# Attention with plain queries, score products per head, and another place and order for the split x pieces

**Profile.** The page is one execution under the profiler, slowest core; times in us unless marked ns, Lnnn a source line. Parts: engine busy times, 40 slices in busy tenths (PEclk is TensorE's granted clock), DMA queues, the critical chain, the costliest instruction groups (busy, mean ns, idle before and its releaser), DMA issues.

```text
span 2065.3 us, 39735 instructions
## 1 busy us (share of the span) xinstructions
PE 1946.0 (94%) x14808; PEld 1924.2 (93%) x14808; DVE 1592.9 (77%) x2355; ACT 891.3 (43%) x1675; POOL 645.1 (31%) x516
## 2 busy tenths in 40 slices
PE   6655899999988999999999999999999999999998
PEld 5554899999988999999999999999999999999998
DVE  4644878778787778987887887887887888788785
ACT  5544565656554534333343333334343243333324
POOL 4522222233322234333223223223332322323310
PEclk9867999999999999999999999999999999999999
DMA  8765866666687657676666767666665766667553
GB/s 194 182 167 214 294 205 204 205 202 224 215 287 274 202 193 249 207 237 210 216 213 217 227 188 237 219 208 212 217 230 186 238 219 209 210 218 229 185 188 98
DMA packets 141868, 440.44 MB, mean 213 GB/s; under 512 B 31856, under 2 KB 31856, under 8 KB 141680
## 3 DMA queue, kind: packets, MB, share of 16 engines
q1 hardware_dynamic: 141680, 437.92, 65.6%
HBM read 400.05 MB, written 37.82 MB: 212 GB/s over the span
## 4 chain that ended last, share of the span: by engine, by line
PE 82%; DVE 7%; issue 5%; DMA 3%; ACT 2%; POOL 1%; SPq 1%; ACTq 0%; DVEq 0%; POOLq 0%
PE ps L1157 26%; PE ps L1155 26%; PE ps L1159 26%; DMA x_store<-pbx 2%; PE ps L1119 1%; PE ps L1133 1%; DVE yacc L943 1%; DMA scratch<-q_dram 1%; DVE ss L852 1%; DVE hb L880 1%; PE ps L1143 1%; ACT ss L678 1%; DVE hb L916 1%; DVE pbx L815 1%; DVE hb L859 1%
## 5 line engine op out<-in xcount | busy, mean ns | idle before, releaser
L1155 PE MATMUL ps<-ss,w2t 128*128 128x288 f32 x2240 | 665.1, 297 | 15.2 <-DVE yacc L943 15.1
L1155 PE MATMUL ps<-xs,w1t 128*128 128x288 f32 x2240 | 662.9, 296 | 15.4 <-DVE hb L916 6.1
L1157 PE MATMUL ps<-ss,w2t 128*128 128x288 f32 x2240 | 668.3, 298 | 0.0
L1159 PE MATMUL ps<-ss,w2t 128*128 128x288 f32 x2240 | 666.1, 297 | 0.0
L1157 PE MATMUL ps<-xs,w1t 128*128 128x288 f32 x2240 | 662.8, 296 | 0.0
L1159 PE MATMUL ps<-xs,w1t 128*128 128x288 f32 x2240 | 662.1, 296 | 0.0
L678 ACT ACTIVATE ss<-hb 128x576 fp32r<-128x576 f32 x560 | 371.9, 682 | 647.0 <-DVE hb L923 383.0
L943 DVE TENSOR_TENSOR yacc<-ps,yacc 128x576 f32<-128x576 f32 x528 | 397.8, 753 | 161.4 <-PE ps L1159 159.4
L852 DVE TENSOR_TENSOR ss<-hb,ss 128x576 fp32r<-128x576 f32 x560 | 420.2, 754 | 30.3 <-ACT ss L678 13.3
L1155 PEld LDWEIGHTS ps<-ss,w2t 128*128 128x128 f32 x2240 | 424.8, 190 | 19.2 <-DVE ss L852 14.4
L1155 PEld LDWEIGHTS ps<-xs,w1t 128*128 128x128 f32 x2240 | 423.4, 189 | 17.7 <-issue 17.6
(11 more groups left out here) (92 smaller groups left out, 1423.8 us busy)
## 6 DMA issues: line engine op xcount, KB each, us to landing
xs<-x_store SPq DMA_DIRECT2D x560, 576.0 KB, 3.8
wraw<-moe_w_dram SPq DMA_DIRECT2D x32, 1024.0 KB, 6.5
x_store<-pbx SPq DMA_DIRECT2D x56, 576.0 KB, 3.8
pbx<-p_store SPq DMA_DIRECT2D x28, 288.0 KB, 4.5
scratch<-k_dram SPq DMA_DIRECT2D x16, 288.0 KB, 4.7
scratch<-q_dram SPq DMA_DIRECT2D x32, 144.0 KB, 5.1
scratch<-v_dram SPq DMA_DIRECT2D x16, 288.0 KB, 4.7
out_dram<-wraw SPq DMA_DIRECT2D x24, 192.0 KB, 2.5
```

What stands on the lines that cost most here:

```text
L1155: nc.tensor.matmul(bank, w_parts[:, step, 0, cols], hi, start=step in FRESH and kt == 0, stop=False, skip_group_check=True)
L1157: nc.tensor.matmul(bank, w_parts[:, step, 0, cols], lo, start=False, stop=False, skip_group_check=True)
L1159: last = nc.tensor.matmul(bank, w_parts[:, step, 1, cols], hi, start=False, stop=kt == 1, skip_group_check=True)
```

**Timings so far.**

- measured time: 2062.36 us (3 runs)
- profiled execution, its own time: 2066.98 us
- its span: 2065.3 us
- PE busy: 1946.0 us (94%)
- VectorE busy: 1592.9 us (77%)
- ScalarE busy: 891.3 us (43%)
- granted PE clock, mean: 0.974
- DMA packets: 141868, of which 31856 under 512 B
- x_store<-pbx, 576 KB each: x56
- scratch<-q_dram, 144 KB each: x32

**Computes.**

```python
# q, k, v: (4, 8, 576, 64); w_in (512, 2048), w_out (2048, 512); w1 (8, 512, 1024), w2 (8, 1024, 512)
scores = q @ k^T / sqrt(64); mask: 0 <= row - col < 64
attn = softmax(scores); x = attn @ v, laid out as (2304, 512)
h = x @ w_in; x = ELU(h) @ w_out
P = exp(x @ w_gate - max), 8 rounds of row and column normalisation
out = sum over e of P[:, e] * (relu(x @ w1[e]) @ w2[e])
```

**Change tried.**

1. The queries are loaded plainly into `q_t` (two heads on 128 partitions, 576 columns), in one transfer per pair with long rows, and no longer scattered into a zeroed tile. Each score product of 128 rows becomes two of 64 rows, one per head.
2. The pieces of chunk 0, and pieces 3 to 6 of chunks 2 and 3, are split directly in the place of `xs` from which TensorE reads them. They are stored as well, for later rounds, but not loaded for the first.
3. The other pieces made during attention use six staging places in the still unused `w2t` instead of two in `pbx`. The high parts of `w2t` are made later in window 0 and 1 for that reason.
4. The transfer queue is written by attention step, with each load and store at the step where it falls due.
5. The pieces of chunks 2 and 3 that are not made in attention move from windows 0 and 1 to windows 1 and 2. Results of four down products of rounds 0 and 1 are copied by ScalarE instead of VectorE.

```diff
-    for p, at in ((3, 0), (4, 1), (5, 2), (6, 3)):
-        XPREP[0][at].append((CHUNKS - 2, p))
-    for p, at in ((0, 4), (1, 5), (2, 6)):
-        XPREP[0][at].append((CHUNKS - 1, p))
-    for p, at in ((3, 1), (4, 1), (5, 2), (6, 2)):
-        XPREP[1][at].append((CHUNKS - 1, p))
+    for w, at, cc, p in ((1, 0, 3, 0), (1, 1, 3, 1), (1, 2, 2, 3), (1, 3, 2, 4), (1, 4, 2, 5), (1, 5, 3, 2), (1, 6, 2, 6),
+                         (2, 2, 3, 3), (2, 3, 3, 4), (2, 4, 3, 5), (2, 6, 3, 6)):
+        XPREP[w][at].append((cc, p))
...
+    DIRECT = [(0, p) for p in range(STEPS)] + [(2, p) for p in range(3, STEPS)] + [(3, p) for p in range(3, STEPS)]
+    EARLY_RING = [(1, p) for p in range(STEPS)] + [(2, p) for p in range(3)]
+    EARLY_SLOTS = 6
+    LATE_RING = [piece for piece in XORDER if piece not in DIRECT and piece not in EARLY_RING]
...
-        q_diag = scratch(SLOTS, BLOCKS, P).rearrange("p (s b q) -> p s b q", s=SLOTS, b=BLOCKS)
+        q_t = scratch(SLOTS, S).rearrange("p (s n) -> p s n", s=SLOTS)
...
+        xst_early = w2t[:].rearrange("p s h n -> p (s h n)")[:, 0:EARLY_SLOTS * 2 * QN] \
+            .rearrange("p (s h n) -> p s h n", s=EARLY_SLOTS, h=2)
...
+        def x_home(cc, p):
+            if (cc, p) in DIRECT:
+                return xs[:, PIECE_STEP[p]]
+            if (cc, p) in EARLY_RING:
+                return xst_early[:, EARLY_RING.index((cc, p)) % EARLY_SLOTS]
+            return xst[:, LATE_RING.index((cc, p)) % 2]
...
-        COPIED = range(FF_ROUNDS, FF_ROUNDS + CHUNKS)
+        COPIED = (0, 1) + tuple(range(FF_ROUNDS, FF_ROUNDS + CHUNKS))
...
+                sp.dma_start(q_t[:, slot, :], q[b, hp]).then_inc(qk_loaded[slot], 16)
                 sp.dma_start(k_t[:, slot, BLK:BLK + S], k[b, hp]).then_inc(qk_loaded[slot], 16)
-                for j in range(2):
-                    sp.dma_start(q_diag[j * DH:(j + 1) * DH, slot, :, j * BLK:(j + 1) * BLK],
-                                 q[b, hp, j * DH:(j + 1) * DH, :].rearrange("d (b n) -> d b n", b=BLOCKS)) \
-                        .then_inc(qk_loaded[slot], 16)
...
-            for pair in range(SLOTS, B * PAIRS):
-                load_queries_keys(pair)
-                for n in range(PARTS * (pair - SLOTS), PARTS * (pair - SLOTS + 1)):
-                    if n in ATT_X:
-                        store_x(*ATT_X[n])
-                load_values(pair)
-            for step in range(STEPS):
-                load_xs(0, step)
...
+            for n in range(ATT_STEPS + 1):
+                pair, part = divmod(n, PARTS)
+                if part == PARTS - 1 and pair + SLOTS < B * PAIRS:
+                    load_queries_keys(pair + SLOTS)
+                pair, part = divmod(n - VALUE_LAG, PARTS)
+                if n >= VALUE_LAG and part == PARTS - 1 and pair + SLOTS < B * PAIRS:
+                    load_values(pair + SLOTS)
+                if n == 3 * PARTS:
+                    load_raw(0, 1)
+                if n - 1 in ATT_X:
+                    store_x(*ATT_X[n - 1])
...
-                        last = nc.tensor.matmul(score_ps(u)[:, i * P:(i + 1) * P], q_diag[:, slot, at, :],
-                                                k_t[:, slot, at * BLK:at * BLK + P], start=False, stop=i == UB - 1)
+                        for j in range(2):
+                            head = slice(j * DH, (j + 1) * DH)
+                            last = nc.tensor.matmul(score_ps(u)[j * BLK:(j + 1) * BLK, i * P:(i + 1) * P],
+                                                    q_t[head, slot, at * BLK:(at + 1) * BLK],
+                                                    k_t[head, slot, at * BLK:at * BLK + P], start=False,
+                                                    stop=i == UB - 1)
...
             def up_step(r, step):
-                pe.wait_ge(xs_loaded[step], 16 * (r + 1))
+                if is_direct(r, step):
+                    pe.wait_ge(x_lo_done, XINDEX[r, STEP_PIECE[step]] + 1)
+                else:
+                    pe.wait_ge(xs_loaded[step], 16 * (r + 1 - directs(r, step)))
```

More of the change, by code:

```diff
@@ L76, in build_program @@
     XPREP = {w: {at: [] for at in range(STEPS)} for w in range(ROUNDS + 1)}
-    for p, at in ((3, 0), (4, 1), (5, 2), (6, 3)):
-        XPREP[0][at].append((CHUNKS - 2, p))
-    for p, at in ((0, 4), (1, 5), (2, 6)):
-        XPREP[0][at].append((CHUNKS - 1, p))
-    for p, at in ((3, 1), (4, 1), (5, 2), (6, 2)):
-        XPREP[1][at].append((CHUNKS - 1, p))
+    for w, at, cc, p in ((1, 0, 3, 0), (1, 1, 3, 1), (1, 2, 2, 3), (1, 3, 2, 4), (1, 4, 2, 5), (1, 5, 3, 2), (1, 6, 2, 6),
+                         (2, 2, 3, 3), (2, 3, 3, 4), (2, 4, 3, 5), (2, 6, 3, 6)):
+        XPREP[w][at].append((cc, p))
     POOL_SUMS = (0, 1, CHUNKS)
     DVE_SUMS = (2, 3, CHUNKS + 1, CHUNKS + 2, CHUNKS + 3)
+    XSUMS = {w: {at: [] for at in range(STEPS)} for w in range(ROUNDS + 1)}
+    XSUMS[0][0] = [(2, i) for i in range(4)]
+    XSUMS[1][6] = [(3, 0), (3, 1)]
+    XSUMS[2][0] = [(3, 2), (3, 3)]
     for c in range(CHUNKS):
@@ L91, in build_program, with is_direct, directs @@
             XPREP[w + 1][at].append((CHUNKS + c, p))
+        if CHUNKS + c in DVE_SUMS:
+            XSUMS[w + 1][1] = [(CHUNKS + c, i) for i in range(4)]
+    XORDER = [(cc, p) for cc in range(2) for p in range(STEPS)] + [(2, p) for p in range(3)]
+    for w in range(ROUNDS):
+        for at in range(STEPS):
+            XORDER += XPREP[w][at]
+    XINDEX = {piece: n for n, piece in enumerate(XORDER)}
+    DIRECT = [(0, p) for p in range(STEPS)] + [(2, p) for p in range(3, STEPS)] + [(3, p) for p in range(3, STEPS)]
+    EARLY_RING = [(1, p) for p in range(STEPS)] + [(2, p) for p in range(3)]
+    EARLY_SLOTS = 6
+    LATE_RING = [piece for piece in XORDER if piece not in DIRECT and piece not in EARLY_RING]
+    def is_direct(r, step):
+        return r < CHUNKS and (r, STEP_PIECE[step]) in DIRECT
+    def directs(r, step):
+        return len([i for i in range(min(r, CHUNKS)) if is_direct(i, step)])
     MAX_WINDOW = GATE_WINDOW + CHUNKS
@@ L209, in build_program @@
         consts_made = sem("consts_made")
-        diag_zeroed = sem("diag_zeroed")
+        edges_zeroed = sem("edges_zeroed")
         mask_placed = sem("mask_placed")
@@ L231, in build_program @@
         x_stored = [sem(f"x_stored{s}") for s in range(2)]
+        x_stored_early = [sem(f"x_stored_early{s}") for s in range(EARLY_SLOTS)]
+        x_stored_direct = [sem(f"x_stored_direct{s}") for s in range(STEPS)]
         xs_loaded = [sem(f"xs_loaded{s}") for s in range(STEPS)]
@@ L282, in unit, with x_stored_as, wait_x_stored @@
             return u // BATCH_UNITS, m // PARTS, m % PARTS, u
+        def x_stored_as(cc, p):
+            if (cc, p) in DIRECT:
+                step = PIECE_STEP[p]
+                return x_stored_direct[step], 16 * (directs(cc, step) + 1)
+            if (cc, p) in EARLY_RING:
+                i = EARLY_RING.index((cc, p))
+                return x_stored_early[i % EARLY_SLOTS], 16 * (i // EARLY_SLOTS + 1)
+            i = LATE_RING.index((cc, p))
+            return x_stored[i % 2], 16 * (i // 2 + 1)
+        def wait_x_stored(engine, cc, p):
+            done, count = x_stored_as(cc, p)
+            engine.wait_ge(done, count)
         ATT_W_SUMS = {8 + n: (0, n) for n in range(4)}
         ATT_W_SUMS.update({26 + n: (1, n) for n in range(4)})
-        ATT_W_HI = {12 + 2 * n: n for n in range(6)}
+        ATT_W_HI = {12 + 2 * n: n for n in range(STEPS)}
         ATT_W_LO = {13 + 2 * n: n for n in range(5)}
@@ L322, in wait_y @@
             if r in COPIED and step in COPY_STEPS:
-                engine.wait_ge(y_copied, len(COPY_STEPS) * (r - FF_ROUNDS) + COPY_STEPS.index(step) + 1)
+                engine.wait_ge(y_copied, len(COPY_STEPS) * COPIED.index(r) + COPY_STEPS.index(step) + 1)
             else:
@@ L333, in load_queries_keys @@
                 slot = pair % SLOTS
[L334 to L337, removed]
+                if pair >= SLOTS:
                     sp.wait_ge(scored, PARTS * (pair - SLOTS + 1))
+                sp.dma_start(q_t[:, slot, :], q[b, hp]).then_inc(qk_loaded[slot], 16)
                 sp.dma_start(k_t[:, slot, BLK:BLK + S], k[b, hp]).then_inc(qk_loaded[slot], 16)
-                for j in range(2):
-                    sp.dma_start(q_diag[j * DH:(j + 1) * DH, slot, :, j * BLK:(j + 1) * BLK],
-                                 q[b, hp, j * DH:(j + 1) * DH, :].rearrange("d (b n) -> d b n", b=BLOCKS)) \
-                        .then_inc(qk_loaded[slot], 16)
             def load_values(pair):
@@ L369, in store_x @@
             def store_x(cc, p):
[L370 to L373, removed]
+                done, _ = x_stored_as(cc, p)
+                sp.wait_ge(x_lo_done, XINDEX[cc, p] + 1)
+                sp.dma_start(x_store[cc, PIECE_STEP[p]], x_home(cc, p).rearrange("p h n -> p (h n)").bitcast(F32)) \
+                    .then_inc(done, 16)
             def load_xs(r, step):
[L376 to L382, removed]
```

(95 more changed lines are left out.)

2 lines of the change are left out of this document (1 added, 1 removed).

**After the run.** The kernel now needs 3.3% less time.

The kernel after takes 1993.33 us (median of 4 runs, 1992.06 to 1996.23), the kernel before 2062.69 us beside it. The ratio is 0.9665, 95% interval 0.9648 to 0.9682: 69 us less. The span of the profiled execution is 1994.3 us; it was 2065.3 us, 71.0 us more.

What follows compares the result with a forecast made beforehand. The prediction held that no engine bounds the kernel up to about 230 us, but transfers and waiting for them. From 2062 us it took 52 us for attention and 20 us for later windows: 1990 us, range 1962 to 2022 us.

Steps and rivals of the forecast that it cites:

- 52 us for attention: Attention, up to the last value product: forecast to end at 137 us instead of 189 us, 52 us earlier.
- 20 us for the windows after: Windows 0 to 2 after attention: no split work in window 0 gives back most lost TensorE time, 20 us net.
- No engine bounds attention; SyncE's queue mixes loads and stores: Up to about 230 us: units need 86 us undisturbed; the rest is transfers and waits, loads and stores blocking each other.
- The two waits of SyncE: SyncE's transfer queue in the kernel before: 70.6 us waiting for value products and 69.9 us for x pieces.
- Small packets hold the DMA engines at 233 GB/s: Query loads in attention: packets under 512 B keep DMA engines 90% busy at 233 GB/s; long x rows reach 357.
- The price of the score products: Attention units: without overlap of two heads, 0.83 us comes twice; a unit takes some 2.5 us, all 48 about 120.
- the way to 2075 us: Score matmuls don't overlap, TensorE's clock stays lower, units exceed 4 us, attention ends near 210 us; chance of slower 0.03.
- The estimate of transfer time: Attention: about 29 MB of pairs, stores and weights have to move, about 100 us at 300 GB/s.
- TensorE's lost matmuls: After attention: 125 matmuls in 30 us at 0.13 us each undisturbed, 14 us lost, about 10 more between 189 and 200.
- 5 us for windows 1 and 2: Windows 1 and 2: some 5 us lost, as VectorE and ScalarE get eleven pieces on top of nearly full work.

**Why the prediction was right, and where two errors cancelled.**

The forecast was 1990 us with 1962 to 2022 us as the range; 1993.33 us was measured. The total is right to 3 us, and that is luck. Its two terms are wrong by about as much in opposite directions: 52 us for attention and 20 us for the windows after it were forecast, and 69.2 and 1.8 us came.

**Main cause.** The kernel before lost most of the time because ScalarE, which also makes the exponentials of the softmax, waited in order for a staging place of an x piece: 58.0 us in nine waits during attention, the longest 19.1 us. The store that would free the place stood in SyncE's queue behind loads of values that waited for value products, and in the longest wait also behind seven loads of round 0 that nobody needed yet. After the change there is no such wait, and attention ends 69.2 us earlier. Each of two parts of the change removes most of it. The due order of the queue alone took the kernel from 2063.3 to 2015.8 us and left 20.4 us of the wait. The kernel after with its queue in the old order and its queries scattered, so that of these three parts only the six places and the in-place split of chunk 0 remained, took 2001.5 us and had none of it. Together they give less than the sum of the two gains, 69 against 47.5 + 61.7 us, since they cure the same wait. With the old order put back alone the kernel took 2001.5 us, with the two staging places put back alone 2006.9 us.

For the 11 us between the 58.0 us of the wait and the 69.2 us a second change is of the right size. TensorE's waits for its first product and for loads in attention fell from 18.1 us (9.7 us at the start, 8.4 us for queries whose load was issued after 1 MB of weights) to 7.0 us (5.6 and 1.4 us). The exact shares stay open: with only the queries plain these waits fell by 6.2 us, to 11.9 us, and the last value product came only 0.6 us earlier (188.22 us), since ScalarE still waited 58.2 us for stores.

**"No engine bounds attention; SyncE's queue mixes loads and stores" was right.** The two waits of SyncE, 70.6 and 69.9 us, were read as the sign. They showed the place but not the cost. In attention alone the queue's waits for x pieces are 32.3 us in the kernel after and 32.1 us in the kernel before, only shorter each. And with the old order put back alone the queue waited 55.5 us for value products again while the kernel lost 8 of its 69 us. Such a wait costs little as long as nobody waits for what stands behind it. The row that carried the cost was ScalarE's wait for a store, and the prediction did not use it.

**"Small packets hold the DMA engines at 233 GB/s" failed.** As a cause of the lost time this step was wrong. With only the queries plain and 18688 small packets gone, the kernel took 2061.8 us against 2063.3 us, a ratio of 0.9991 (0.9976 to 1.0005). With the queries scattered again in the kernel after it took 1997.6 us against 1993.3 us. Both edits also change the price of the score products, by up to 7 us the other way, so a share of the packets of that order is not excluded. Between 20 and 50 us the engines' busy share fell from 0.91 to 0.73 with the plain queries alone. The small packets did cost transfer time, but transfers were not what the units waited for. The kernel after moves 239 GB/s between 20 and 50 us at a share of 1.05, with 545 of 3149 packets under 512 B, where the kernel before had 5480 of 7329 and 211 GB/s at 0.91. Per busy share that is about the same rate, so 233 GB/s was no sure sign of small packets either. The Trainium skill, "DMA: Bandwidth & Descriptors", section "Specifications", gives 512 B as the least transfer for line rate. The fall of the busy share is in line with that; the page doesn't say whether the rate is on the path, and here it was not.

**The price of the score products was put too high.** The prediction took 0.83 us twice, a unit of 2.5 us and 120 us for 48 units. The twelve instructions of 64x64 with 128 columns are busy for 0.87 us and the unit takes 1.94 us, against 1.80 us before: 0.14 us x 48 = 7 us in place of the 34 us from 86 to 120 us. The two heads lie on different rows and columns of the array, and their products overlap: twice the instructions take 0.04 us more. The Trainium skill, "TensorEngine Tiling (Array Packing)", section "Key Properties", says that different tiles can execute in parallel; the 0.87 us for twice the instructions agrees. The lower price is likely a part of why attention ended 17 us earlier than forecast (119.6 against 137 us): 48 units of 2.5 us after a first product at 5.6 us would have ended near 126 us at the earliest. No run tested it. The lower price is also why the way to 2075 us, with TensorE at its lower clock and units of over 4 us, was not taken: the granted clock between 20 and 110 us was 0.89 to 1.00.

**The estimate of transfer time was a little low.** 29 MB at 300 GB/s were to take 100 us. In the kernel after 31.6 MB move in the first 120 us, at 263 GB/s in the mean. The DMA engines are busy for 0.91 to 1.05 of the time from 20 to 110 us, at 239 to 314 GB/s, and attention ends at 120 us. With the wait gone, transfers and VectorE (28.62 of 30 us busy) are near their limit.

**The 20 us for the windows after attention failed.** The idle time was there, but it did not come back: from the last value product to the end it is 1874.7 us, against 1876.5 us. In the first 80 us after the last value product, up to the start of window 3, TensorE is idle for 14.6 us in the kernel before and for 14.4 us in the kernel after. By the start of one sum of VectorE that comes once a window, window 0 became 6.2 us shorter and windows 1 and 2 became 1.3 and 4.0 us longer. With the eleven pieces put back in windows 0 and 1 the kernel took 1996.6 us with a span of 1993.4 us. The prediction counted TensorE's lost matmuls as recoverable and took off 5 us for windows 1 and 2, which was the right size for those (5.4 us). The wrong term is what window 0 would give back. After the last value product 60 of its 84 matmuls are left in both kernels, 8 us at 0.134 us each. The first product of round 1 starts 19.9 us after the last value product in the kernel before (208.73 us) and still 14.2 us after it in the kernel after (133.84 us), 6 us more than those matmuls take. No split operation is left in that stretch. TensorE waits there, in four waits of 5.0 us together, for the chain from a product through ScalarE's copy and VectorE's sum to the next buffer. In all from 120 to 205 us it waits 2.9 us for the ELU (L980), 2.6 us for the copy (L701), 2.4 us for the sum (L939), 5.0 us for VectorE taking in the results of down products (L1007) and 1.5 us for the split of the hidden values (L911). No run shortened this chain, so that it is what holds window 0 is read from the waits and not tested.

**What to carry to other kernels.**

When an engine that feeds the critical path also fills staging buffers, look in its own waits for "waits for a store": here they cost the whole pipeline, while long waits of the issuing queue cost little by themselves. Such a wait has two cures, a store issued when it is due or enough places to ride over a late one. Once one is in, the other is worth much less (here 8 and 14 us instead of 47 and 62 us), so undoing one part at a time makes each look unimportant; add each part alone as well. Before moving work from one stage to another, ask whether the stage that it leaves is held by that work or by a chain that stays, and whether the stage that receives it has room.

**What the runs showed of the hardware that was not expected.**

- Score products for two heads as 64x64 tiles on different rows and columns take 0.87 us for twelve instructions of 128 columns; six instructions on the full 128x128 array take 0.83 us.
- The rate of the DMA engines at a full busy share differed with what they moved: 239 GB/s at 1.05 in the kernel after between 20 and 50 us (3149 packets, 2.3 KB in the mean), 409 GB/s at 1.02 in the kernel before between 155 and 160 us, while seven 576 KB loads of x ran (4.1 KB in the mean from 155 to 165 us). The kernel before got 211 GB/s at 0.91 with packets of 0.9 KB in the mean (20 to 50 us), which is about the same rate per busy share as with 2.3 KB. What sets it was not measured.
